# Attention projections on 64 partitions per head in place of block-diagonal pairs of heads

### Which function is being tuned?

```python
# q, k, v: (4 batches, 8 heads, 576 rows, 64); w_phi: (64, 128)
def phi(x):
    proj = np.einsum('bhsd,df->bhsf', x, w_phi)
    proj = proj - np.max(np.abs(proj), axis=-1, keepdims=True)
    return np.concatenate([np.exp(proj), np.exp(-proj)], axis=-1)
q_p, k_p = (phi(q), phi(k))
kv = np.einsum('bhsf,bhsd->bhfd', k_p, v)
z = np.sum(k_p, axis=2)
num = np.einsum('bhsf,bhfd->bhsd', q_p, kv)
den = np.einsum('bhsf,bhf->bhs', q_p, z)[..., None] + 1e-06
return (num / den).astype(np.float32)
```

### What was edited?

Each head has its own matmul, with its 64 partitions and 128 columns: 24 matmuls a unit in place of 12. Even heads (partitions 0 to 63) go to the bank `psP[0]`, odd ones (64 to 127) to `psP[1]`, in turn. Both banks are now filled to the end of the projection. So it waits for both subtractions of the unit before at its start, and the subtractions, which each write every second head of `phi`, wait until all heads of the older unit in that half of `phi` were read. The weight operand always has 128 columns, also in the units of 64 rows.

```diff
--- before.py
+++ after.py
@@ -288,19 +288,19 @@
                         last.then_inc(t_done, 1)
 
                     def project(b, u):
-                        n = tiles[u % NJ][1]
 
                         pe.wait_ge(t_rest, b * NU + u + 1)
+                        if not (first_batch(b) and u == 0):
+
+                            pe.wait_ge(sub_done, (b * NU + u) * 2)
                         for hp in range(HH):
-                            if hp % 2 == 0 and not (first_batch(b) and u == 0):
-
-                                pe.wait_ge(sub_done, (b * NU + u) * 2 - 1 + hp // 2)
                             for i, (x, w) in enumerate(((featT_hi, w_hi), (featT_hi, w_lo), (featT_lo, w_hi))):
-                                mm = nc.tensor.matmul(psP[hp // 2][:n, (hp % 2) * 256:(hp % 2) * 256 + 256],
-                                                      x[:, u % 2, hp, :n], w[:, :, :].rearrange("p a f -> p (a f)"),
-                                                      start=(i == 0), stop=(i == 2))
-                            if hp % 2:
-                                mm.then_inc(p_done, 1)
+                                for r in range(2):
+                                    own = slice(r * D, (r + 1) * D)
+                                    mm = nc.tensor.matmul(psP[r][:, hp * FEAT:(hp + 1) * FEAT], x[own, u % 2, hp, :], w[own, r, :],
+                                                          start=(i == 0), stop=(i == 2))
+                                    if hp == HH - 1 and i == 2:
+                                        mm.then_inc(p_done, 1)
 
                     def sum_kv(b, j):
                         n = tiles[j][1]
@@ -488,22 +488,23 @@
                                                     psP[hb][:n, :].rearrange("p (h f) -> p h f", h=4), AX.X, ALU.max,
                                                     apply_absolute_value=True).then_inc(mx_done, 1)
 
-                    def phi_free(b, u, hb):
+                    def phi_free(b, u):
 
                         if u < 2:
                             if not first_batch(b):
-                                dve.wait_ge(qt_done, (b * NJ + u - 2) * NG + 2 * hb + 2)
+                                dve.wait_ge(qt_done, (b * NJ + u - 1) * NG)
                         elif u < NJ + 2:
-                            dve.wait_ge(kv_done, (b * NJ + u - 2) * 2 + hb + 1)
+                            dve.wait_ge(kv_done, (b * NJ + u - 1) * 2)
                         else:
-                            dve.wait_ge(qt_done, (b * NJ + u - 2 - NJ) * NG + 2 * hb + 2)
+                            dve.wait_ge(qt_done, (b * NJ + u - 1 - NJ) * NG)
 
                     def subtract(b, u):
                         n = tiles[u % NJ][1]
                         for hb in range(2):
-                            phi_free(b, u, hb)
+                            if hb == 0:
+                                phi_free(b, u)
                             dve.wait_ge(mx_done, (b * NU + u) * 2 + hb + 1)
-                            nc.vector.tensor_tensor(phi[:n, u % 2, 4 * hb:4 * hb + 4, 0, :],
+                            nc.vector.tensor_tensor(phi[:n, u % 2, hb:H:2, 0, :],
                                                     psP[hb][:n, :].rearrange("p (h f) -> p h f", h=4),
                                                     mx[:n, u % 2, 4 * hb:4 * hb + 4].unsqueeze(2).to_broadcast([n, 4, FEAT]),
                                                     ALU.subtract).then_inc(sub_done, 1)
```

### What did one profiled run look like?

The page is one execution under the profiler, slowest core; times in us unless marked ns, Lnnn a source line. Parts: engine busy times, 40 slices in busy tenths (PEclk is TensorE's granted clock), DMA queues, the critical chain, the costliest instruction groups (busy, mean ns, idle before and its releaser), DMA issues. The chain is left out here.

```text
span 1010.2 us, 18671 instructions
## 1 busy us (share of the span) xinstructions
PE 983.8 (97%) x5956; PEld 905.6 (90%) x5957; DVE 496.2 (49%) x1163; ACT 370.6 (37%) x583; POOL 124.0 (12%) x168
## 2 busy tenths in 40 slices
PE   5999999999999999999999999999999999999994
PEld 5999999999999999999999999999978888888883
DVE  4655565565643455455355455446465443545421
ACT  3464564645632322222222232232162333435420
POOL 6860000000000000100100100100112222122110
PEclk9999899898999999999999999999999999999998
DMA  9852324220132101001000100100151523354310
GB/s 222 201 139 68 75 68 88 62 73 1 43 111 84 53 1 55 9 0 33 30 0 21 41 0 1 62 1 1 38 204 54 177 80 125 122 182 149 116 54 19
DMA packets 86875, 72.29 MB, mean 72 GB/s; under 512 B 65819, under 2 KB 66079, under 8 KB 86824
## 3 DMA queue, kind: packets, MB, share of 16 engines
q1 hardware_dynamic: 81608, 54.79, 19.3%
q0 software_dynamic: 5216, 16.84, 5.1%
HBM read 126.52 MB, written 14.82 MB: 140 GB/s over the span
## 5 line engine op out<-in xcount | busy, mean ns | idle before, releaser
L1233 ACT ACTIVATE silu<-psG 128x384 f32<-128x384 f32 x72 | 35.4, 492 | 259.8 <-PE psV L1014 259.8
L1379 DVE TENSOR_TENSOR hid<-psV,silu 128x384 f32<-128x384 f32 x72 | 40.1, 556 | 175.5 <-ACT silu L1233 175.5
L1014 PE MATMUL psG<-xT_hi,first_chunks 128*128 128x384 f32 x576 | 124.8, 338 | 1.4 <-DVE xT_lo L1372 1.4
L1014 PEld LDWEIGHTS psG<-xT_hi,first_chunks 128*128 128x128 f32 x576 | 103.0, 188 | 6.4 <-issue 1.6
L1014 PE MATMUL psV<-xT_hi,last_chunks 128*128 128x384 f32 x432 | 98.8, 337 | 0.0
L1030 PE MATMUL psO<-wo_hi,hT_hi 128*128 128x512 f32 x216 | 85.3, 395 | 0.0
L1030 PE MATMUL psO<-wo_hi,hT_lo 128*128 128x512 f32 x216 | 85.3, 395 | 0.0
L1030 PE MATMUL psO<-wo_lo,hT_hi 128*128 128x512 f32 x216 | 84.7, 392 | 0.0
L506 DVE TENSOR_TENSOR phi<-psP,mx 128x512 f32<-128x512 f32 (+1 forms) x80 | 55.0, 689 | 56.6 <-PE psKV L318 42.0
L1014 PEld LDWEIGHTS psV<-xT_hi,last_chunks 128*128 128x128 f32 x432 | 77.9, 188 | 0.0
L318 PE MATMUL psKV<-v_one,phi 128*128 128x65 f32 (+1 forms) x640 | 77.7, 281 | 0.0
(11 more groups left out here) (236 smaller groups left out, 1896.9 us busy)
## 6 DMA issues: line engine op xcount, KB each, us to landing
raw_weights<-in_moe_w_dram SPq DMA_DIRECT2D x42, 2048.0 KB
routed_rows<-x SPq DMA_DIRECT2D x6, 774.0 KB, 4.5
row_tile<-attn_rows SPq DMA_DIRECT2D x6, 768.0 KB, 5.7
k_nat<-in_k_dram SPq DMA_DIRECT2D x16, 256.0 KB, 3.4
v_one<-in_v_dram SPq DMA_DIRECT2D x16, 256.0 KB, 5.1
q_nat<-in_q_dram SPq DMA_DIRECT2D x16, 256.0 KB, 3.3
attn_rows<-x_out SPq DMA_DIRECT2D x16, 256.0 KB, 2.2
stage<-in_moe_w_gate_dram POOLq DMA_DIRECT2D x8, 384.0 KB, 4.9
```

What stands on the lines that cost most here:

```text
L1014: mm = nc.tensor.matmul(bank[:, 0:BLK], w[k][:, f * P:(f + 1) * P], x[:, k, :], start=(n == 0), stop=(n == PARTS * KT - 1))
L1233: nc.scalar.activation(silu[:, f % 2, :], psG[f % 2][:, 0:BLK], ACT.Silu).then_inc(silu_done, 1)
L1379: nc.vector.tensor_tensor(hid[:, f % 2, :], psV[f % 2][:, 0:BLK], silu[:, f % 2, :], ALU.mult).then_inc(hid_done, 1)
```

### What were the times without the change?

| what | value |
|---|---|
| median of the timed runs | 1006.91 us |
| profiled execution: time, span | 1011.97 us, 1010.2 us |
| TensorE matmul busy, share of span | 983.8 us, 97% |
| TensorE weight loads busy | 905.6 us, 90% |
| VectorE, ScalarE, GpSimd busy | 496.2, 370.6, 124.0 us |
| span 80 to 240 us (attention): matmul busy | 160 of 160 us, granted clock 0.96 |

### What happened to the run time?

New time over old: 1.0829, so slower.

The changed kernel takes 1095.46 us at the median, against 1006.91 before; the ratio is 1.0829 (95% interval 1.0750 to 1.0909). The profiled execution is the fastest: 1080.70 us, with a span of 1078.9 us against 1010.2.

A forecast was written before the change was run, and what follows sets the result against it. The prediction took TensorE to bound the attention stage: 1007 us + 25 for gaps - 4 for paired halves = 1028 us, and with a little for the clock 1031 us, range 1004 to 1083.

The forecast's parts named there:

- A little for a clock that idle TensorE may lose: Attention stage: small addition for a lower TensorE clock after idle time, taking the sum from 1028 to 1031 us.
- The gaps, 1.2 us, 20 times, 25 us: Key half: the projection waits for both VectorE subtractions, leaving TensorE idle 1.2 us, five times a batch, 25 us in all.
- Pairs of heads at 0.11 us, 4 us less: Projections: even and odd halves load and stream side by side, 12 pairs in 1.3 us a unit; held the likelier.
- the serial halves: Projections: even and odd halves run one after the other, 2.6 us a unit, 47 us more, 1079 us in all.
- The way to a faster kernel, pairs at 0.06 us: Projections: pairs bound by 128 columns, 29 us less, against waits of 1.0 us, 20 us: 998 us; faster had chance 0.12.

### Why was the prediction wrong: right way, the clock mis-sized?

The change made the kernel 88 us slower, 1095.46 us in place of 1006.91, and the main cause is TensorE's clock: about 53 us at the medians, some 46 in the profiled execution, the fastest. The change makes key units (units of k) with gaps and with projections of 128 columns, and in those TensorE stays at its lower level, 1.2 GHz, for the whole key half of the first batch and, in the profiled execution, for most of that of the third, where the granted clock is 0.50 from 198 to 243 us. With the gaps of the changed kernel filled by transposes of no use, which leave its key units as long (6.73 us against 6.66), it took 1042.11 us in place of 1095.46. Waits, at most 20 us, and longer units, 8 us, make up most of the rest. The prediction was 1031 us with a range to 1083, whose upper end came from the halves of a pair running one after the other and not from the clock; the measured time lies above it.

- *"A little for a clock that idle TensorE may lose", 3 us.* This is the term that failed; it was 53. The prediction took the clock as a small correction to the gaps, but it follows from two parts of the change together. The coarse waits alone, with the 256-column projections of before, took 1036.77 us, and there the clock came up in the third unit. Per-head matmuls with a third buffer for `phi`, which takes the gaps away, took 1047.22 us: about 8 us by longer units, and most of the other 32 by the first batch, whose key half never left half pace. Both together also lost most of a later key half: in the changed kernel's profile the sums go from 3.79 to 7.09 us at about 197 us and come back at about 244. The waits alone cost 30 us and the per-head matmuls alone 40; together they cost 88.
- *The gaps, 1.2 us, 20 times, 25 us.* The mechanism was right: VectorE's subtractions now begin when the sums of the unit two earlier end, and the next projection waits for both. At full clock the wait adds 1.0 us to a key unit (6.66 us against 5.64 with a third buffer), so 20 us at most; in the profiled execution the 20 gaps sum to 14.4 us, as they are shorter where TensorE is slow.
- *Pairs of heads at 0.11 us, 4 us less.* Right in the rate, wrong in the sum. (By the prediction's own figures 40 x (1.44 - 1.3) is 5.6 us and not 4, and the serial halves' 40 x 1.2 is 48 us and not 47; neither changes the forecast much.) Even and odd heads do run side by side: a pair starts every 0.11 us, and with the same matmuls stretched over all 128 partitions each took 0.11 us by itself, and the kernel 53.6 us longer than with pairs and the same three buffers (1100.83 us against 1047.22). This agrees with the Trainium skill (TensorEngine Tiling (Array Packing), Key Properties), that row tiles work in parallel. But 0.1 to 0.2 us is lost at either end of the projection, so units came out 0.24 us longer in the key half and 0.14 us in the query half (7.34 us against 7.20): 20 x 0.24 + 20 x 0.14 = 8 us more. Stretched over 128 partitions, with the same columns and banks, the projection lost nothing there (0.36 us from the transposes to the first matmul, as before the change, against 0.54 with pairs), so the loss belongs to the matmuls on 64 partitions. The kernel before has it too: the sums of a unit of 64 rows start 0.21 us after the last 256-column matmul (42.99 to 43.20 us), those of 128 rows 0.12 us after. The Trainium skill says in the same section that a change of tiling mode drains TensorE; the trace agrees that time is lost at such a change, but can't show that it is a drain.
- *The way to a faster kernel, pairs at 0.06 us.* It didn't happen: a pair starts every 0.11 us. Half the columns gave next to nothing, as matmuls with 128 weight columns start every 0.11 us even when they stream only 65 columns (32 sums in 3.68 us), and the 256-column ones had started every 0.12 us.

The profiled execution adds up: 68.7 us of span = 14.4 us of gaps + 8 us of longer units + 46 us that are left for the clock. By its timeline the sums run at half pace from about 17 to 84, 146 to 156, 197 to 244 and 306 to 316 us, 134 us in which half is lost, 67 us; before, such stretches were about 3 us at the start and one of 7 us in each batch, at its key unit of 64 rows, 16 us lost. The difference, 51 us, is near those 46; some of it is gaps inside the slow stretches. The execution at the median has a granted clock of 0.946, against 0.963 here, and takes 15 us more.

What keeps the clock low in the key half is narrowed down, not settled. It doesn't need the 64 partitions, as the first batch ran at half pace with all 128 at work too (7.03 us for 32 sums), nor the gaps (7.09 us without any). What the kernels with a lost first half share is projections that stream 128 columns for each weight load in place of 256, and that fill two banks in turn; the two weren't taken apart. But the transposes that bring the clock back stream 128 columns too, in another type and at the same 0.11 us, so the number of columns alone doesn't explain it. What does was not tried and stays open.

### What carries over to other kernels?

Where TensorE never idles, its clock is part of the bill: before a change that puts gaps in or shortens the streams of matmuls, look in the timeline for matmuls of one form with two lengths, and price the stage at the slower one as well. Splitting a matmul gains little where the weight loads already set nearly its pace, even when the halves run side by side: here 0.11 us a pair against 0.12 us for the whole. Filling a new bank to its end before handing it on turns an early release into a wait for everything: write down when the last reader is done before merging two waits into one.

### What did the runs show of the hardware that was not expected?

- TensorE can stay at half pace although it is never idle: with per-head matmuls and three buffers a key unit took 10.62 us through the whole first key half, in place of 5.64, and ten 128x128 transposes (2.34 us for the first ten) were enough to bring it back for the units behind them.
- Useless work, ten transposes in each gap, made the changed kernel 53 us faster.
- The granted clock shown for a stretch can read 1.00 while matmuls run at half pace, as at 20 to 80 us of the changed kernel, where the trace has no clock record yet; the length of one known group (3.79 or 7.09 us for 32 sums) is the surer sign.
- The changed kernel's time scatters more than that of the kernel before: 1080.70 to 1095.46 us, with granted clocks of 0.963 and 0.946, against 1006.52 to 1012.01 us in the five executions of the kernel before beside it.
